# Attention before a mixture of experts: fp32 scores on two row halves of TensorE, raw turns of keys and queries, maxima by parts

## What was changed

Keys and queries are turned as they come from memory, in fp32, two keys of 64 dimensions side by side in a block of 128: after the turn the even keys lie in rows 0 to 63 and the odd ones in rows 64 to 127, and the queries are doubled into both halves. A score tile is then four fp32 matmuls with 64 rows of contraction and 288 columns, two for each part c, one on each row half, each half into a bank of its own. The exponentials of a part are taken with that part's own maximum; small operations by batches of slots work out by how much each part lies below the common maximum, and GpSimd's normalisation multiplies each part by its own scale. The slot order of turns, scores and values on TensorE is a new one; the two heads' main tiles share one product of 512 columns each, and the 64 + 64 rest queries have a product of their own once a pair.

```diff
-                    parts = [(kq[par][:, h, at + t * P:at + (t + 1) * P], kq[par][:, h, cols])
-                             for at in (q_hi_at, q_lo_at)]
...
-                for i, (left, right) in enumerate(parts):
-                    last = nc.tensor.matmul(bank[:, 0:chunk], left, right, start=(i == 0), stop=(i == len(parts) - 1))
+            def score(g, s, c):
+                par = g % 2
+                if s > 0 or g > 0:
+                    pe.wait_ge(exp_done[c], slots * g + s)
+                for u in range(2):
+                    if s != full:
+                        last = nc.tensor.matmul(s_ps[c][:, u, 0:part], qt[par][rows(u), s, :],
+                                                kt[par][rows(u), int(s > full), columns(c)], start=True, stop=True)
+                        continue
+                    for h in range(2):
+                        last = nc.tensor.matmul(s_ps[c][rows(h), u, 0:part], qt[par][rows(u), s, rows(h)],
+                                                kt[par][rows(u), h, columns(c)], start=True, stop=True)
+                last.then_inc(s_done[c], 1)
...
+            def kq_blocks(piece):
+                if piece in (KA, KB):
+                    return [merged(k_raw[piece == KB][:, 2 * m:2 * m + 2, :]) for m in range(lanes)]
+                if piece == TAILS:
+                    return [merged(k_tail[:]), merged(tail_sum[:])]
+                return [merged(q_sum[piece == QB][:, t, :, :]) for t in range(full)]
...
+            def multiply(i):
+                pair, j = i // key_tiles, i % key_tiles
+                pe.wait_ge(t_out[0], i + 1)
+                pe.wait_ge(t_out[1], i + 1)
...
+                for h in range(2):
+                    last = nc.tensor.matmul(pv_ps[rows(h), :], values[pair % 2][:, h, j, :],
+                                            pt[i % 2][:, h * main:(h + 1) * main], start=(j == 0),
+                                            stop=(j == key_tiles - 1))
...
+            def multiply_rest(pair, at, s):
...
+                for j in range(key_tiles):
+                    for h in range(2):
+                        last = nc.tensor.matmul(third_ps[rows(h), 0:rest], values[pair % 2][:, h, j, :],
+                                                pt_rest[:, j, rows(h)], start=(j == 0), stop=(j == key_tiles - 1))
...
+                    if i is not None:
+                        turn_tiles(i, 0)
+                        turn_tiles(i, 1)
+                    third_visit(at, s, at)
+                    if at < pairs:
+                        score_tile(at, s, at)
+                    if m is not None:
+                        multiply(m)
+                    if has_rest_product(at, s):
+                        multiply_rest(at - 1, at, s)
...
-                nc.vector.tensor_reduce(maxes[:, e, c:c + 1], bank, AX.X, ALU.max).then_inc(max_done, 1)
+                nc.vector.tensor_reduce(lows[:, g % 2, s, c:c + 1], s_ps[c][:, :, 0:part], AX.XY, ALU.max,
+                                        negate=True).then_inc(low_done[c], 1)
+            def merge_lows(g, b):
...      # low = min of both parts' lows; below = low - lows (2 small operations, each waits for the one before)
+            def merge_scales(g, b):
...      # weighted, total, recips, scales (4 small operations, each waits for the one before)
...
+                act.wait_ge(low_done[c], slots * g + s + 1)
+                nc.scalar.activation(two_halves(probs[g % 2][:, s, :])[:, :, columns(c)], s_ps[c][:, :, 0:part],
+                                     ACT.Exp, bias=lows[:, g % 2, s, c:c + 1], scale=1.0,
+                                     accum_out=sums[:, g % 2, s, c:c + 1]).then_inc(exp_done[c], 1)
...
+                        nc.gpsimd.tensor_scalar(where, where, scales[:, g % 2, s, c:c + 1], 1.0, ALU.mult,
+                                                ALU.mult).then_inc(norm_done if c else half_scaled, 1)
```

More of the change, by code:

```diff
@@ L47, in build_attention @@
     per_batch = heads // 2
-    chunk = seq // 3
     slots = 2 * full + 1
-    ahead = queries // 2 + rest // 2
-    assert slots == key_tiles == 9 and 2 * rest == P and 2 * dim == P and chunk == 3 * P
+    half = seq // 2
+    part = half // 2
+    main = full * P
+    pieces = key_tiles - 1
+    lanes = pieces // 2
+    tail_keys = seq - pieces * P
+    assert slots == key_tiles == 9 and 2 * rest == P and 2 * dim == P and part <= BANK
+    assert tail_keys == 2 * rest and half == lanes * P + rest and main == BANK
     q_heads = q.rearrange("b h (i f) d -> (b h) i (f d)", f=2)
-    k_heads = k.rearrange("b h (p j) d -> (b h) p j d", j=key_tiles)
-    v_pairs = v.rearrange("b (g two) (p j) d -> (b g) p two (j d)", two=2, j=key_tiles)
+    k_heads = k.rearrange("b h n d -> (b h) n d")
+    v_heads = v.rearrange("b h n d -> (b h) n d")
     QUARTER = 0.25
     assert QUARTER * QUARTER == 0.5 * dim ** -0.5
-    q_hi_at, q_lo_at = seq, seq + full * P
-    kq_cols = seq + 2 * full * P
-    TAIL = 4
+    KA, QA, TAILS, KB, QB = range(5)
+    kq_slots = {0: KA, 1: QA, 2: TAILS, 6: KB, 7: QB}
+    rest_slots = (3, 4, 5)
+    rest_blocks = key_tiles // len(rest_slots)
+    batches = ((0, 3), (3, 6), (6, 8), (8, 9))
     with ExitStack() as ctx:
@@ L96, in build_attention, with in_arena @@
-        tail_hl = sb("tail_hl", [P, 2, 2, dim], F32R)
+        stages = 4
+        at_column = [arena]
+        def in_arena(name, shape):
+            size = 1
+            for n in shape[1:]:
+                size *= n
+            at_column[0] += size
+            return place(nc, name, at_column[0] - size, shape)
+        k_raw = [in_arena(f"k_raw{h}", [P, pieces, dim]) for h in range(2)]
+        k_tail = in_arena("k_tail", [P, 2, dim])
+        q_raw = [in_arena(f"q_raw{h}", [P, full, 2 * dim]) for h in range(2)]
@@ new lines, in build_attention @@
+        q_tail = in_arena("q_tail", [P, 2 * dim])
+        q_sum = [in_arena(f"q_sum{h}", [P, full, 2, dim]) for h in range(2)]
+        kt = [in_arena(f"kt{i}", [P, 2, half]) for i in range(2)]
+        qt = [in_arena(f"qt{i}", [P, slots, P]) for i in range(2)]
+        probs = [in_arena(f"probs{i}", [P, slots, seq]) for i in range(2)]
+        assert 2 * w_chunks * d_ff <= at_column[0] - arena - slots * seq
+        w_raw = in_arena("w_raw", [P, stages, d_ff])
+        assert at_column[0] <= arena + 4 * w_chunks * d_ff
@@ L107, in build_attention @@
[L107 to L114, removed]
+        pt = [sb(f"pt{i}", [P, 2 * main]) for i in range(2)]
@@ new lines, in build_attention @@
+        pt_rest = sb("pt_rest", [P, key_tiles, P])
+        lows = sb("lows", [P, 2, slots, 2])
+        low = sb("low", [P, 2, slots])
+        below = sb("below", [P, 2, slots, 2])
+        raises = sb("raises", [P, 2, slots, 2])
+        sums = sb("sums", [P, 2, slots, 2])
+        weighted = sb("weighted", [P, 2, slots, 2])
+        total = sb("total", [P, 2, slots])
+        recips = sb("recips", [P, 2, slots])
+        scales = sb("scales", [P, 2, slots, 2])
+        s_ps = [ctx.enter_context(nc.psum_tensor(f"s_ps{c}", [P, 2, BANK], F32)) for c in range(2)]
@@ L129, in build_attention @@
[L129 to L132, removed]
[L133 to L137 removed]
+        s_done = [sem(f"s_done{c}") for c in range(2)]
@@ L189, in group_of, with turned_index, multiplied_index @@
[L189 to L198, removed]
+        def turned_index(at, s):
+            i = slots * at + s - slots - 1
+            return i if 0 <= i < key_tiles * pairs else None
+        def multiplied_index(at, s):
+            i = slots * at + s - slots - 2
+            return i if 0 <= i < key_tiles * pairs else None
@@ new lines, in has_kq, with has_rest, has_rest_product @@
+        def has_kq(at, s):
+            return s in kq_slots and at + 1 < pairs
+        def has_rest(at, s):
+            return s in rest_slots and 1 <= at <= pairs
+        def has_rest_product(at, s):
+            return s == slots - 1 and 1 <= at <= pairs
+        third_before = {}
+        counts, last = {"kq": 0, "rest": 0, "x": 0}, None
+        for at in range(pairs + 2):
+            for s in range(slots):
+                for kind, there in (("kq", has_kq(at, s)), ("rest", has_rest(at, s)), ("x", has_rest_product(at, s))):
+                    if there:
+                        third_before[at, s] = last
+                        counts[kind] += 1
+                        last = (kind, counts[kind])
@@ new lines, in kq_count, with sum_count, rows, columns @@
+        def kq_count(n, piece):
+            return 5 * (n - 1) + piece + 1
+        def sum_count(n, piece):
+            return 3 * n + {QA: 0, TAILS: 1, QB: 2}[piece]
+        def rows(h):
+            return slice(h * dim, (h + 1) * dim)
+        def columns(c):
+            return slice(c * part, (c + 1) * part)
+        def two_halves(block):
+            return block.rearrange("p (u n) -> p u n", u=2)
+        def twice(source):
```

(138 more changed lines are left out.)

686 lines of the change are left out of this document (229 added, 457 removed).

## The computation

```python
# q, k, v: (4, 8, 1152, 64) fp32; scale = 1/8
q_pool = q.reshape(B, H, S // 2, 2, D).mean(axis=3)          # 576 queries
scores = scale * np.matmul(q_pool, k.transpose(0, 1, 3, 2))   # 576 x 1152 for each head
scores = scores - np.max(scores, axis=-1, keepdims=True)
attn = np.exp(scores)
attn = attn / (np.sum(attn, axis=-1, keepdims=True) + 1e-09)
x = np.matmul(attn, v)                                        # (4, 8, 576, 64)
# x as 2304 x 512 rows -> dense SoLU/LayerNorm stage -> routed experts
```

## Where the time went without the edit

| what | before |
|---|---|
| median of 3 runs | 1154.51 us |
| profiled execution, its own time | 1152.63 us |
| its span | 1150.6 us |
| granted TensorE clock, mean of the span | 0.987 |
| busy over the span: PE, DVE, ACT, POOL | 1109.4, 768.4, 626.9, 461.2 us |
| busy in 100 to 600 us (500 us): PE, DVE, ACT, POOL | 493.9, 380.1, 325.4, 288.1 us |
| granted clock in 100 to 600 us | 1.00 |
| value products of two neighbouring slots start at | 304.39 and 308.06 us |

### One profiled run, no edit

How to read it: one execution, slowest core, us unless ns; L and a number is a source line. 1 busy time by engine, 2 the same in 40 slices (tenths; PEclk the granted TensorE clock), 3 DMA queues, 4 the chain that set the end, 5 groups by cost and what they waited for, 6 DMA issues and landing times. The chain is left out here.

```text
span 1150.6 us, 20760 instructions
## 1 busy us (share of the span) xinstructions
PE 1109.4 (96%) x6641; PEld 868.4 (75%) x6641; DVE 768.4 (67%) x1929; ACT 626.9 (54%) x1344; POOL 461.2 (40%) x466
## 2 busy tenths in 40 slices
PE   7799999999999999999989999998889999999996
PEld 6677777777777777776568888887668888888885
DVE  6687777787777778778656999998775733324110
ACT  5676666666666676665537434345346643334221
POOL 6766566666565666643421212225103212112101
PEclk9899999999999999999999999999899999999998
DMA  4211122211122211002240000004365652411100
GB/s 125 76 48 42 44 63 63 62 42 44 42 62 63 63 53 51 23 21 95 74 148 19 28 19 28 19 20 174 115 233 205 214 221 89 143 38 39 46 20 1
DMA packets 55843, 85.60 MB, mean 74 GB/s; under 512 B 10094, under 2 KB 28526, under 8 KB 55600
## 3 DMA queue, kind: packets, MB, share of 16 engines
q1 hardware_dynamic: 51728, 72.91, 19.7%
q0 software_dynamic: 4000, 11.28, 3.0%
HBM read 74.73 MB, written 11.27 MB: 75 GB/s over the span
## 5 line engine op out<-in xcount | busy, mean ns | idle before, releaser
L598 DVE TENSOR_REDUCE maxes<-s_ps 128x1 f32<-128x384 f32 x432 | 226.2, 548 | 34.3 <-PE s_ps L416 24.7
L329 POOL TENSOR_SCALAR probs<-probs,recips 128x1152 f32<-128x1152 f32 x128 | 157.7, 1232 | 161.4 <-DVE recips L615 161.4
L416 PE MATMUL s_ps<-kq 128*128 128x384 f32 x768 | 197.5, 367 | 10.5 <-ACT probs L762 8.4
L624 DVE COPY pt<-even_ps 128x384 f32<-128x384 f32 x279 | 155.4, 557 | 77.8 <-PE even_ps L455 77.7
L489 PE MATMUL pv_ps<-pt,values 128*64 128x320 f32 (+1 forms) x1152 | 171.5, 418 | 1.2 <-DVE pt L624 0.7
L731 ACT COPY pt<-odd_ps 128x384 f32<-128x384 f32 x144 | 69.0, 479 | 133.1 <-PE odd_ps L455 133.1
L1100 POOL DMA_INDIRECT out<-junk,target_rows x25 | 29.6, 1185 | 260.7 <-ACT junk L1807 260.4
L416 PEld LDWEIGHTS s_ps<-kq 128*128 128x128 f32 x768 | 123.6, 192 | 11.9 <-ACT probs L762 8.0
L455 PE MATMUL even_ps<-ident,probs 128*128 128x128 f32 x693 | 130.2, 286 | 1.5 <-DVE pt L624 1.4
L455 PEld LDWEIGHTS even_ps<-ident,probs 128*128 128x128 f32 x693 | 82.0, 142 | 60.7 <-issue 51.2
L489 PEld LDWEIGHTS pv_ps<-pt,values 128*64 128x64 f32 x1152 | 70.4, 136 | 72.4 <-issue 35.7
(11 more groups left out here) (293 smaller groups left out, 2411.1 us busy)
## 6 DMA issues: line engine op xcount, KB each, us to landing
w_raw_e<-in_moe_w SPq DMA_DIRECT2D x60, 512.0 KB, 5.4
k_raw<-in_k SPq DMA_DIRECT2D x32, 288.0 KB, 2.9
values<-in_v SPq DMA_DIRECT2D x16, 576.0 KB, 3.9
token_rows<-x_rows SPq DMA_DIRECT2D x18, 256.0 KB, 2.0
q_raw<-in_q SPq DMA_DIRECT2D x32, 128.0 KB, 3.0
q_raw<-in_q SPq DMA_DIRECT2D x16, 256.0 KB, 3.1
w_raw<-in_moe_w_in SPq DMA_DIRECT2D x4, 512.0 KB, 5.8
w_raw<-in_moe_w_out SPq DMA_DIRECT2D x4, 512.0 KB, 3.9
```

What stands on the lines that cost most here:

```text
L329: nc.gpsimd.tensor_scalar(part, part, recips[:, par, s:s + 1], 1.0, ALU.mult, ALU.mult).then_inc(norm_done, 1)
L416: last = nc.tensor.matmul(bank[:, 0:chunk], left, right, start=(i == 0), stop=(i == len(parts) - 1))
L598: nc.vector.tensor_reduce(maxes[:, e, c:c + 1], bank, AX.X, ALU.max).then_inc(max_done, 1)
L624: nc.vector.tensor_copy(pt[(par + s) % 2][:, i * 3 * P:(i + 1) * 3 * P], bank[:, 0:3 * P]).then_inc(t_out[i], 1)
```

## Timing with the edit

Faster: a run takes 2.3% less time than it did.

The changed kernel takes 1128.39 us (1127.52 to 1129.12, 4 runs) against 1154.47 us (1153.88 to 1155.37, 4 runs): ratio 0.9773, with a 95% interval of 0.9756 to 0.979, 26 us faster.

The account below looks back on a forecast made before the run. TensorE was taken as the bound: 2.0 + 10.6 + 10.3 + 8.9 = 31.8 us a pair against 33.0, plus 0.3 for hold-ups. Gaining 0.9 x 16 = 14 us and about 6 elsewhere gave 1134 us, between 1100 and 1172.

Parts of the forecast that it names:

- TensorE is the bound where the change acts: Steady slot: TensorE's work fills nearly the whole 3.67 us between one start of the value products and the next.
- The instructions come to 31.8 us a pair, with few waits left, against 33.0: TensorE, a pair after the change: 2.0 key and query turns, 10.6 values, 10.3 scores, 8.9 other turns; 33.0 before.
- 0.25 us of waiting in each slot: Steady slot before the change: TensorE was taken to wait 0.25 us, included in the 33.0 us a pair.
- A pair of heads takes 9 x 3.67 = 33.0 us before: Steady part of the kernel before: nine slots of 3.67 us each make up a pair of heads.
- The new scores take 1.1 us a slot, 10.3 a pair, if the row halves overlap: TensorE's fp32 scores on 64 rows each: about 1.1 us a slot, with overlap as seen in the start stage.
- Against 9.5 us a pair for the old scores: Old score products on TensorE: four take 0.62 us, six about 0.95, a pair of heads 9.5.
- The turns stay 8.9, the values come to 10.6: TensorE, a pair: 81 turns unchanged at 8.9 us; values 9.0 plus an estimated 1.6 for the rest product, against 10.1.
- VectorE and ScalarE fit, but merging slots may hold TensorE up; 0.3 us a pair: VectorE about 28 us a pair, ScalarE about 27, under 31.8; merging slots with 3.8 us of VectorE add 0.3 a pair.
- The strongest way to the slower side: Loop of scores, maximum, exponential sets the slot at 3.85 us: 1.6 us a pair more, about 1180 us; slower 0.23.
- About 6 us from the start and the last nine slots: Outside the steady pairs: about 6 us gained from the shorter start, without splits, and the last nine slots.

## Afterwards

### Why the prediction was right, and which of its terms were off

The forecast was 1134 us, between 1100 and 1172, faster. The kernel took 1128.39 us, 26 us faster than before (ratio 0.9773, interval 0.9756 to 0.979). The direction and the engine that binds were right for the reason given; that the size came out close was in part luck, as the point on the 31.8 us below shows.

**The main cause.** In the steady part TensorE runs without a gap in both kernels (busy 400.00 us of 400 in each, at a granted clock of 1.00), and a pair of heads takes 32.78 us of it in place of 34.09: 1.31 us a pair, 16.9 us over the 13 pairs of full length. Nearly all of that is the turns of keys and queries. The kernel before turned 36 blocks a pair (split into high and low parts, rounded) at 0.087 us each, 3.13 us; the change turns 18 in fp32 at 0.109 us, 1.96 us; the difference is 1.17 us a pair. The runs take the step apart:

- With half of the turns left out of the kernel before, its pair took 32.60 us, 1.5 less, and the kernel 1132.04 us.
- The other half in fp32 in place of rounded is 18 x 0.022 = 0.4 us more by the distances of starts, about 33.0. The changed kernel with the old form of score products, six fp32r products of 384 columns a tile, took 32.99 us a pair (1131.07 us). So the new slot order brings nothing with the old products, within the 0.2 us a pair or so to which turns can be priced this way.
- The fp32 scores on row halves take the last 0.21 us, to 32.78 (1128.39 us).
- With the 18 turns of the changed kernel made twice it took 1156.42 us, the whole gain gone.

The form of the scores matters chiefly through the turns: fp32r scores needed each key and query as a high and a low part, both turned, and the fp32 ones need them once. Of the rest of the 24.6 us up to the next stage, 4.4 lie before the first value product (45.63 in place of 50.06 us) and 3.5 behind the steady pairs. The medians differ by 26.1 us and the profiled executions by 23.5; the 1.5 us between 24.6 and 26.1 aren't placed.

**"TensorE is the bound where the change acts."** Right. For the reason above, and because taking the third maximum from VectorE in the kernel before left its steady pair as it was, 34.08 against 34.09 us. That run was still 6 us faster (1148.13 us), by an earlier start: in the first 50 us, before there is a pair to turn and multiply, TensorE waits for the exponentials.

**"The instructions come to 31.8 us a pair, with few waits left, against 33.0."** Here the forecast was lucky. Its own terms for the kernel before, 3.3 for turns of keys and queries, 10.1 for values, 9.5 for scores and 8.9 for turns of probabilities, also come to 31.8. By them the change saves TensorE no work at all, and the whole gain was to come from 1.2 us of waits that vanish, less 0.3 for slots that the other engines might hold up. TensorE had no wait to lose in the steady part. The distances between starts give, in us a pair:

| | forecast change | measured before | measured after | change |
|---|---|---|---|---|
| turns of keys and queries | -1.3 | 3.13 | 1.96 | -1.17 |
| values | +0.5 | 10.1 | 10.1 | 0 |
| scores | +0.8 | 10.4 | 10.5 | +0.1 |
| turns of probabilities | 0 | 8.8 | 8.8 | 0 |
| left over | -0.9 | 1.7 | 1.4 | -0.3 |
| pair | -0.9 | 34.09 | 32.78 | -1.31 |

What is left over is no idle time in either kernel, but mostly the longer distances where TensorE passes from one kind of product to another. The forecast took it for 0.25 us of waiting in each slot. Two costs that it gave the change, 1.3 us in all, were hardly there, and the 0.9 us of waits that it took off weren't either; the errors nearly cancel.

**"A pair of heads takes 9 x 3.67 = 33.0 us before."** Off. It takes 34.09 us: the tile with the rest queries of both heads needs twelve products in place of six, and the six more cost 1.04 us (6 x 0.173). The slot that the prediction multiplied by nine was one of the seven ordinary ones. The pair after the change was put too low as well, 32.1 with the 0.3 us added, for 32.78.

**"The new scores take 1.1 us a slot, 10.3 a pair, if the row halves overlap."** Right: 1.17 us a slot, 10.5 a pair. They overlap: with both products put on one row half the kernel took 1250.14 us, in a single run, and the scores 2.13 us a slot. The Trainium skill, "TensorE: Matmul & The Clock Gate", in "Part 3: Packing small matmuls — row/col tiling", says that matmuls on different tiles of the array run at once, each starting some 4 ns after the one before. That they run at once the trace bears out; the starts are 7 ns apart here.

**"Against 9.5 us a pair for the old scores."** Too low; it is 10.4, 60 products of 0.173 us. The rest tile seems to be in the 9.5, which is ten times 0.95; what was too small is the price. The prediction took four products for 0.62 us and six for 0.95. The start of the next turns shows that four take 306.96 - 306.19 = 0.77 us, in the kernel before:

```profile
306.19 0.93 PE L416 MATMUL s_ps<-kq 128*128 128x384 f32 x4
306.96 0.38 PE L455 MATMUL even_ps<-ident,probs 128*128 128x128 f32 x2
```

So the new form of the scores was thought to cost 0.8 us a pair and costs 0.1 by these sums; with the old form in the changed kernel the pair is even 0.21 us longer.

**"The turns stay 8.9, the values come to 10.6."** The turns stayed (81 x 0.109 = 8.8). The values are 8 x 1.01 + 0.91 + 1.15 = 10.1 us a pair with the narrow rest product, where the old ones were 9 x 1.12 = 10.1. The fold into one shape brought nothing; the estimate of 1.6 us for the rest product was too high, it takes 1.15.

**"VectorE and ScalarE fit, but merging slots may hold TensorE up; 0.3 us a pair."** Not needed. The maxima at 752 ns and the copy at 690 ns came as forecast (0.75 and 0.7 us). In a pair of 32.8 us VectorE is busy for 25.7 us and ScalarE for 22.3, where about 28 and 27 were forecast; TensorE never waits. The strongest way to the slower side, a loop of 3.85 us a slot, did not come: the slot is 3.64 us, and TensorE has no wait in it. In the run with doubled key turns the slot of 4.08 us is longer by the 0.44 us that four turns take.

**"About 6 us from the start and the last nine slots."** Right in kind, a little low: 4.4 and 3.5 us. The first scores start 3.6 us earlier (7.96 for 11.57 us). No run tells how much of this the missing splits bring. Part of it is given back in the profiled execution: the granted clock averages 0.59 and 0.56 in 18 to 24 and 24 to 30 us of the changed kernel, which is about 10 us at the lower level (1.2 GHz), after TensorE had waited several times for exponentials; the kernel before has 1.00 there. Both have some 7 us at the lower level again between 36 and 60 us (0.72 in 36 to 48 us after, 0.76 before). This differs between executions: the kernel with half of the scores moved, whose first pair is worked in the same way, was at the lower level for about 7 us in all and came to its first value product at 43.67 us.

What the prediction did not see is what the slot order guards. With half of the new scores moved between the two groups of probability turns, the same work took 1173.11 us: 45 us more than the changed kernel, with TensorE busy throughout. Each visit to the row halves, from turns and back, costs about 0.35 us around the products. The old slot order also made its scores in two stretches with turns between; with the new products it would have had two visits a slot as well, an inference that no run tests on the whole old order. So the new order gained nothing over the old kernel, but it keeps the new products from losing more than the whole change brings.

The Trainium skill, "TensorEngine Tiling (Array Packing)", in "Key Properties", says that a change of tiling mode drains the engine. By that statement one would look for such a toll at every change between full array, row halves and column halves. The gaps of 0.33 in place of 0.24 us between the scores' last record and the next product, from row to column halves, are of that kind. So are those in the kernel before between its last fp32r score product, on the full array, and the value products on column halves, 0.27 in place of 0.17 us. Products that stay on the full array have no such gap: in the kernel before, the starts of the last turn and of the second score product are 0.29 us apart, where a turn and a product take 0.28 by themselves. This makes the change of shape the likely cause of the toll. Neither that nor the drain is shown by a run of its own, as none puts large fp32 products of the full array in that place.

### What to carry to other kernels

When one engine is busy in every microsecond of the steady part, count its instructions over a whole period, special slots included, and price each by the distance between starts. Add up the kernel before in the same way: what is left over between its terms and its measured period must be explained before a change is expected to remove it. Priced so, two runs with more or fewer turns of 0.1 us were foretold to within 2 us (1158 and 1131 us forecast, 1156.42 and 1132.04 measured), and a third of the old kernel's maxima taken away changed nothing in its steady pair. Two 64-row fp32 products on the two halves of the array cost here as much as one (0.236 and 0.242 us a record), but keep them in one stretch: each entry and exit cost more than a turn.

### What the runs showed of the hardware

- A change between full-array turns and row-half products cost TensorE about 0.35 us for the way in and out (3.89 us a slot with two such stretches, 3.53 with one), none of it shown as idle time in the profile; from full-array turns to full-array fp32r products and back no such toll can be read.
- In the steady part, at a granted clock of 1.00, an fp32 turn of a 128 x 128 block took 0.109 us and an fp32r one 0.087, so rounding a block first saves a fifth of its turn, but splitting it in two makes two of them.
- VectorE's maximum over 576 columns in two banks took 752 ns, over 384 columns in one bank 548 ns: if the time is a fixed part and a part by columns, these two numbers give an estimate of 0.14 us for the fixed part, which fewer, longer reductions save.
